# Turning the rows of two token blocks with VectorE and small DMAs instead of TensorE

**Profile.** The page is one execution under the profiler, slowest core; times in us unless marked ns, Lnnn a source line. Parts: engine busy times, 40 slices in busy tenths (PEclk is TensorE's granted clock), DMA queues, the critical chain, the costliest instruction groups (busy, mean ns, idle before and its releaser), DMA issues.

```text
span 701.1 us, 12308 instructions
## 1 busy us (share of the span) xinstructions
PE 691.5 (99%) x3536; PEld 564.6 (81%) x3537; DVE 361.2 (52%) x821; ACT 217.8 (31%) x511; POOL 444.6 (63%) x280
## 2 busy tenths in 40 slices
PE   8999999999999999999999999999999999999997
PEld 6777788888888888888887888888888888888885
DVE  6888522222343223442265755656555565565654
ACT  7899432223422225222251211122111211121111
POOL 8899879500004000059669989969994999976372
PEclk9999999999999999999999999999999999999999
DMA  7565494000003000053283698596887888867677
GB/s 237 184 210 219 143 324 186 1 0 1 1 0 121 1 0 0 0 207 108 82 324 105 208 310 259 205 314 214 263 277 239 271 273 266 269 191 216 201 246 256
DMA packets 70305, 121.49 MB, mean 173 GB/s; under 512 B 8320, under 2 KB 36096, under 8 KB 69760
## 3 DMA queue, kind: packets, MB, share of 16 engines
q1 hardware_dynamic: 28320, 63.66, 27.3%
q10 hardware_dynamic: 38112, 44.84, 19.1%
q0 software_dynamic: 3840, 12.59, 5.3%
HBM read 81.74 MB, written 39.32 MB: 173 GB/s over the span
## 4 chain that ended last, share of the span: by engine, by line
PE 93%; ACT 4%; DVE 1%; another core or an unknown queue 1%; issue 0%; POOL 0%; ACTq 0%; DVEq 0%; POOLq 0%
PE bank L1813 23%; PE bank L1768 23%; PE bank L1625 19%; PE bank L1677 19%; PE bank L1580 3%; ACT arena L863 3%; PE bank L1542 2%; PE bank L1571 2%; PE bank L1780 1%; PE bank L1699 1%; DVE arena L1133 1%; PE bank L1634 0%; DVE arena L1155 0%; PE bank L1692 0%; PE bank L1750 0%
## 5 line engine op out<-in xcount | busy, mean ns | idle before, releaser
L722 POOL TENSOR_TENSOR ring<-ring_raw,ring 128x2048 fp32r<-128x2048 f32 x32 | 147.7, 4617 | 2.5
L1813 PE MATMUL bank<-ring,hidT_hi 128*128 (+1 forms) x448 | 138.3, 390 | 0.0
L720 POOL TENSOR_TENSOR ring<-ring_raw,ones 128x2048 fp32r<-128x2048 f32 x32 | 115.3, 3605 | 30.3 <-DMA ring_raw<-in_moe_w 30.3
L781 POOL DMA_INDIRECT sorted_x<-y_rows,arena x24 | 23.6, 982 | 169.8 <-DVE arena L1272 163.4
L1768 PE MATMUL bank<-ring,xsT_hi 128*128 x464 | 124.3, 390 | 0.0
L1677 PE MATMUL bank<-gated_hi,w_out_sb 128*128 128x512 f32 x384 | 118.5, 390 | 0.0
L1768 PEld LDWEIGHTS bank<-ring,xsT_hi 128*128 128x128 f32 x464 | 87.0, 188 | 18.2 <-issue 0.3
L1206 DVE TENSOR_TENSOR bank<-bank,arena 128x512 f32<-128x512 f32 x48 | 33.6, 699 | 129.0 <-ACT arena L930 129.0
L1813 PEld LDWEIGHTS bank<-ring,hidT_hi 128*128 128x128 f32 x448 | 83.9, 188 | 17.3
L1813 PE MATMUL bank<-ring,hidT_lo 128*128 (+1 forms) x224 | 87.2, 389 | 0.0
L1677 PEld LDWEIGHTS bank<-gated_hi,w_out_sb 128*128 128x128 f32 x384 | 71.9, 188 | 14.8
(11 more groups left out here) (222 smaller groups left out, 1002.3 us busy)
## 6 DMA issues: line engine op xcount, KB each, us to landing
ring_raw<-in_moe_w SPq DMA_DIRECT2D x48, 512.0 KB, 5.6
hid_by_lane<-hid ACTq DMA_DIRECT2D x28, 512.0 KB, 3.8
hid_lanes<-hid_by_lane ACTq DMA_DIRECT2D x28, 512.0 KB
ring_raw<-in_moe_w SPq DMA_DIRECT2D x8, 1024.0 KB, 7.3
sorted_y<-ys ACTq DMA_DIRECT2D x30, 256.0 KB
xs<-sorted_x ACTq DMA_DIRECT2D x100, 64.0 KB
sorted_y<-zeros SPq DMA_DIRECT2D x1, 4864.0 KB, 25.7
arena<-in_k SPq DMA_DIRECT2D x7, 520.0 KB, 6.6
```

Of the source, the lines that this page charges most:

```text
L720: pool.tensor_tensor(hi, raw, one_like(raw), ALU.mult).then_inc(rounded, 1)
L722: ins = pool.tensor_tensor(lo, raw, hi.bitcast(F32), ALU.subtract)
L781: pool.indirect_dma_start(out=sorted_x[:, :], out_offset=bass.IndirectOffsetOnAxis(ap=row_at[k][:, kk:kk + 1], axis=0), in_=y_rows_all[:, ...
L1813: last = pe.matmul(bank[into][:, :], x[:, c * P:(c + 1) * P], ring[:, bass.ds(at * 2 * WE + (w + CH * FE + c * DM), DM)], start=c == 0 and ...
```

**Old kernel.**

| | before |
|---|---|
| median of 3 runs | 702.19 us (702.04 to 702.5) |
| span of the profiled execution | 701.1 us |
| PE busy | 691.5 us, 99% |
| DVE busy | 361.2 us, 52% |
| ACT busy | 217.8 us, 31% |
| POOL busy | 444.6 us, 63% |
| chain of waits, share of PE | 93% |

**Reference program.**

```python
x = attention(q, k, v)                      # (1536, 512)
h = x @ w_in                                # (1536, 2048)
x = (h - tanh(h)) @ w_out                   # (1536, 512)
noisy = x @ w_gate + log1p(exp(x @ w_noise)) * noise
top2 = two largest of the 8 in each row, softmax of the two as weights
out[token] = sum over its two experts of weight * (relu(x[token] @ w1[e]) @ w2[e])
```

**Modification.** For the first two token blocks TensorE no longer turns `x2T` and ScalarE no longer copies the turned rows. In their place VectorE does one transpose of 32x32 squares for each of the four feature chunks `c` of the block, into one of two buffers, after the hidden chunks 0, 1, 2 and 4 of the next block. SyncE issues 16 DMAs per feature chunk (64 per block), from SBUF to SBUF: each moves 32 partitions x 4 pieces of 128 bytes to the place where the rows belong. The buffers are used in turn, so VectorE's third and fourth transposes wait for the landing of the first and second chunk's DMAs. GpSimd's scatter waits for all 64 DMAs. The transpose of the logits on TensorE moves from behind the first hidden chunk to behind the second, and TensorE's wait for ScalarE's copies goes. The second buffer is the tile `zeros`, so VectorE first waits until the DMAs that fill DRAM with zeros are done. The third block is turned as before.

```diff
--- before.py
+++ after.py
@@ -63,7 +63,8 @@
     HALF = FC // 2
     CAP = TOK
     ROUTE_LOADS = 16 * (2 + NBLK)
-    LOOP_BANKS = (2, 3, 4, 5)
+    TURN_AT = (0, 1, 2, 4)
+    SPREAD = 16 * 4 * 4
     LAST_BANKS = (3, 4, 5, 0)
     QUAD = 4
     LANE = P // QUAD
@@ -259,6 +260,10 @@
         gated_hi = [place_at(f"gated_hi{u}", gated_at + 2 * u * BLK, [BLK], F32R) for u in range(G)]
         gated_lo = [place_at(f"gated_lo{u}", gated_at + (2 * u + 1) * BLK, [BLK], F32R) for u in range(G)]
         part([2 * G * BLK])
+
+
+        turned_rows = [part([TT + KB, SK]), zeros[:, :].rearrange("p (n r) -> p n r", r=SK)]
+        assert (TT + KB) * SK == BLK
 
 
         used[0] = behind_routing
@@ -425,6 +430,8 @@
         logits_out = sem("logits_out")
         y_turned = sem("y_turned")
         rows_out = sem("rows_out")
+        rows_turned = sem("rows_turned")
+        rows_landed = [sem(f"rows_landed{u}") for u in range(2)]
         logits_ready = sem("logits_ready")
         route_act = sem("route_act")
         route_dve = sem("route_dve")
@@ -592,6 +599,25 @@
                          zeros[:, None, :].to_broadcast([P, TILES - FILLED, DM])).then_inc(zero_filled, 16)
 
 
+            def spread_rows(blk, c):
+
+                sp.wait_ge(rows_turned, KB * blk + c + 1)
+                if c == 0 and blk > 0:
+
+                    sp.wait_ge(scattered, 16 * TOP * KB * blk)
+                for a in range(QUAD):
+                    for b in range(QUAD):
+                        lane = slice(b * LANE, (b + 1) * LANE)
+                        sp.dma_start(y_rows_all[a * LANE:(a + 1) * LANE, :, c * P + b * LANE:c * P + (b + 1) * LANE],
+                                     turned_rows[c % 2][lane, :, :].rearrange("s (k a) r -> s a k r", a=QUAD)[:, a, :, :]
+                                     ).then_inc(rows_landed[c % 2], 16)
+
+
+            for blk in range(NBLK - 1):
+                for c in range(CH):
+                    spread_rows(blk, c)
+
+
             def load_rows(at):
                 sp.dma_start(xs[:, :], sorted_x[bass.ds(at, P), :]).then_inc(xs_loaded, 16)
 
@@ -772,9 +798,10 @@
                         split_w_in(PAIRS + fc - 2)
 
 
-            def scatter(known, copied):
+            def scatter(known, *there):
                 pool.wait_ge(zero_filled, 32)
-                pool.wait_ge(rows_out, copied)
+                for rows_there, n in there:
+                    pool.wait_ge(rows_there, n)
                 pool.wait_ge(rows_ready, known)
                 for kk in range(KB):
                     for k in range(TOP):
@@ -783,13 +810,14 @@
                             in_=y_rows_all[:, kk, :], in_offset=None).then_inc(scattered, 16)
 
             with pool.Fori(1, NBLK) as blk:
-                scatter(pool.snap(pool.to_reg(blk + 0)), pool.snap(pool.to_reg(KB * blk)))
+                landed = pool.snap(pool.to_reg(SPREAD * 2 * blk))
+                scatter(pool.snap(pool.to_reg(blk + 0)), (rows_landed[0], landed), (rows_landed[1], landed))
 
             for j in range(4):
                 pool.wait_ge(first_loaded[j], 16)
                 splits += 1
                 split(*split_piece(0, j), splits, (None, up_split, None, down_split)[j])
-            scatter(NBLK, KB * NBLK)
+            scatter(NBLK, (rows_out, KB))
 
 
             for e in range(1, E):
@@ -945,9 +973,9 @@
                 act.wait_ge(routed, blk + 1)
                 act.copy(logits_row[:, :], logits_by_expert_t).then_inc(logits_out, 1)
 
-            def block_rows(blk, banks, order=range(KB)):
+            def block_rows(banks, order):
                 for kk in order:
-                    act.wait_ge(y_turned, blk * KB + kk + 1)
+                    act.wait_ge(y_turned, kk + 1)
                     act.copy(y_rows[kk], bank[banks[kk]][:, :]).then_inc(rows_out, 1)
 
             def block_logits(blk):
@@ -979,8 +1007,6 @@
                     if fc == 0:
                         block_routed(blk - 1)
                     block_round(blk, fc)
-                    if fc == 0:
-                        block_rows(blk - 1, LOOP_BANKS)
                     if fc == 1:
                         block_logits(blk - 1)
                     if fc == 3:
@@ -1052,7 +1078,7 @@
             block_routed(NBLK - 1)
             block_logits(NBLK - 1)
             block_ln(NBLK - 1)
-            block_rows(NBLK - 1, LAST_BANKS, (3, 0, 1, 2))
+            block_rows(LAST_BANKS, (3, 0, 1, 2))
 
             rows_turned_out(1, 1)
             act.wait_ge(first_half_ready, 1)
@@ -1216,6 +1242,15 @@
                     dve.tensor_copy(x2T[:, c, :], bank[2 + c][:, :]).then_inc(x2T_dve, 1)
 
 
+            def turn_block(blk, c):
+
+                if c >= 2:
+                    dve.wait_ge(rows_landed[c % 2], SPREAD * (2 * blk + c // 2))
+                if c % 2 == 0:
+                    dve.wait_ge(x2T_act, 2 * blk + c // 2 + 1)
+                dve.transpose(turned_rows[c % 2], x2T[:, c, :].rearrange("p (n s) -> p n s", s=SK)).then_inc(rows_turned, 1)
+
+
             steps = [0]
 
             def link(ins):
@@ -1299,12 +1334,15 @@
                     attn_out(PAIRS - 1, fc)
             dve.wait_ge(route_loaded, ROUTE_LOADS)
             dve.wait_ge(consts_ready, 8)
+            dve.wait_ge(zero_filled, 32)
             dve.tensor_copy(carry[:, 1, :], region[:, :]).then_inc(ranks_read, 1)
             with dve.Fori(1, NBLK) as blk:
                 block_out(blk - 1)
 
                 for fc in range(FC):
                     block_hidden(blk, fc)
+                    if fc in TURN_AT:
+                        turn_block(blk - 1, TURN_AT.index(fc))
                     if fc == 3:
                         route_noise(blk - 1)
                     if fc == 5:
@@ -1730,12 +1768,8 @@
 
                     if fc == 0:
                         route(blk - 1)
-                        for kk in range(KB):
-                            turn_tokens(kk, LOOP_BANKS)
+                    if fc == 1:
                         turn_logits(blk - 1)
-                    if fc == 2:
-
-                        pe.wait_ge(rows_out, KB * blk)
                     if fc == 7:
                         rank_tokens(blk - 1)
                     if fc >= 2:
@@ -1832,7 +1866,7 @@
             turn_tokens(3, LAST_BANKS)
             up_half(0, 0, 1, CH, first_half_ready)
 
-            pe.wait_ge(rows_out, KB * (NBLK - 1) + 1)
+            pe.wait_ge(rows_out, 1)
             turn_rows(1)
             up_half(0, 1, 0, 2)
             rank_tokens(NBLK - 1)
```

**After the run.** The kernel needs nearly the same time, 0.45% less.

| | before | after |
|---|---|---|
| median | 702.31 us (5 runs, 702.04 to 702.58) | 698.76 us (5 runs, 697.95 to 700.24) |
| span of the profiled execution | 701.1 us | 696.1 us |
| PE, DVE, ACT busy | 691.5, 361.2, 217.8 us | 687.6, 365.6, 214.5 us |

The ratio after to before is 0.9955, with a 95% interval of 0.9944 to 0.9967: 0.45% faster.

A forecast was written before the change was run, and what follows sets the result against it. Where the change acts, the prediction took TensorE, issuing matmuls back to back, to bound the kernel. It forecast 699.2 us: 702.2 less 3.6 for the transposes, plus 0.6 for small stalls; range 698.2 to 704.5 us.

The forecast's parts named there:

- Both groups go, so 3.6 us leave the path: TensorE, first two blocks: removing 16 transposes of 1.80 us per block takes 3.6 us off the path setting the end.
- VectorE's transpose takes about 1.15 us: VectorE, after the first hidden chunk at 173.00: one transpose takes about 1.15 us, so the first turned tile arrives near 174.2.
- At a pitch of 0.65 us the last of 16 is issued at 184.0 and lands at 186.9: SyncE, first block: 16 small DMAs per tile, landing 2.9 us after issue; VectorE's third transpose waits, ending at 188.0.
- The waits are hidden, or cost some tenths of a microsecond: Sixth hidden chunk: ready near 190.1, wanted by TensorE at 190.6; fourth transpose's margin under 1 us; tenths per block at most.
- The 0.6 us put aside for stalls: Whole kernel: 0.6 us added to the forecast time for small stalls.
- The other side: a longer pitch stalls TensorE: SyncE's issues: at 0.85 us pitch, 32 take 6.4 us more, stalling TensorE 5 to 6 us per block; about 710 us.

**Why the prediction was right, and where a term was off.**

The prediction was 699.2 us, 702.2 less 3.6 for TensorE's transposes plus 0.6 for small stalls; the change measured 698.76 us against 702.31, 0.9955 with an interval of 0.9944 to 0.9967. The mechanism was right: TensorE's time for the transposes is the gain, and the added work is hidden in the stage where it runs. That the sum came so near is partly luck, as two of its terms were off in opposite directions.

**The main cause.** TensorE sets the time in the token-block stage, and it was freed of 16 transposes in each of two blocks. With these transposes put back and all else of the change kept, the kernel took 702.5 us, the time of the kernel before (702.22 on the same chip; ratio 1.0007, interval 0.9995 to 1.0018). In the traces, TensorE's stretch between the first and the third block's routing was 179.16 us before, 175.84 after and 179.25 with the transposes back.

**"Both groups go, so 3.6 us leave the path."** Right in kind, too large by 0.3: the stretch became 3.32 us shorter. Before, the 16 transposes hold TensorE for 1.80 us from their first start to the next instruction, and the logits' transpose behind them for 0.03, 1.83 us together. Against that, the two hidden chunks up to the first projection take 5.73 us now, the logits' transpose between them included, and took 5.55 before: 1.83 - 0.18 = 1.65 us a block. Most of the 0.18 shows at the seams. Two matmuls of this stream usually start 0.23 us apart. The first one behind the logits' transpose was followed after 0.31 us before; now the first one behind the routing is followed after 0.34 and the first one behind the logits' transpose after 0.32. The seam behind short float32 matmuls used to be passed once, now twice.

**"VectorE's transpose takes about 1.15 us."** It took 0.70. The row that was used is for a transpose from SBUF to PSUM with a strided result; here both sides are SBUF and each row is contiguous. These two differences weren't separated by a run. The Trainium skill's page "VectorE: DVE Perf Modes", in the section on the errata, gives (N + 151)/0.96 ns for a float32 `tensor_tensor`, 691 ns at 512 elements. Taken as an estimate for this transpose of 512 elements it would have been nearer: the trace's 702 to 712 ns lie within 3.1% of it.

**"At a pitch of 0.65 us the last of 16 is issued at 184.0 and lands at 186.9."** The last of these 16 DMAs was issued at 183.4 and landed 3.2 us later, at 186.6, and VectorE's third transpose began at 186.71. Three differences nearly offset one another. The first DMA went out at 173.2 and not at 174.2 (0.44 us of that because this execution reached its routing earlier than that of the kernel before, and 0.45 by the faster transpose), the pitch was 0.68 us, and the landing took 3.2 us and not 2.9. The landing of 2.9 us was near by luck: most of these DMAs landed after 1.8 us, and in the second block, at a pitch of 0.64 us, the decisive one did too. Why the one in the first block took longer isn't shown.

**"The waits are hidden, or cost some tenths of a microsecond."** They cost nothing that a trace can show. VectorE stood 7.31 us in front of its third transpose, and the hidden chunk behind it was ready 0.9 us before TensorE wanted it (0.5 us in a second trace of the changed kernel). The forecast had 0.5 us there. For the fourth transpose it had under 1 us, and that was 2.2 us. With no transposes, no small DMAs and no waits for them, the same stretch took 175.85 us and the kernel 698.7 us. The 0.6 us put aside for stalls was the second term that was off, in the other direction than the first: it rested on no row, and nothing in the traces takes its place. So the sum came out 0.4 us from the measured one.

**The other side: a longer pitch stalls TensorE.** This mechanism is real, and the change stands close to it. With the first chunk's 16 DMAs of a block split into 32 halves, the kernel took 720.4 us: TensorE stood 8.77 and 7.34 us in front of the sixth hidden chunk. The price forecast for such a stall held only the wait; the two also cost 2.2 and 2.5 us at half clock behind them.

**What stays open.** The profiled spans differ by 5.0 us and not by 3.3. 0.4 us lies ahead of the first routing, and the stretch behind the third routing is 350.5 us after and 351.7 before. With TensorE's transposes put back it is 350.4, with nothing turned 351.2, so it doesn't follow the transposes, and with one trace of the kernel before it can't be said whether the change has any part in it. A second series of the changed kernel had a median of 700.18 us; its trace has the same 175.85 us stretch, but it reached the first routing 2.0 us later, with TensorE's clock at 0.83, 0.50 and 0.82 in the windows from 16 to 22 us, in the attention stage, which the change doesn't touch. Why the clock falls there in some executions isn't shown, nor why 7 of the 12 executions of the changed kernel are in the slower group (699.94 us and more) and none of the 6 with nothing turned.

**What to carry to other kernels.**

Where TensorE runs without gaps, the change is worth what TensorE stops doing, and here the added work was free in its stage because each of its waits ended before TensorE asked: write down for every wait when it ends and when the result is needed, since a VectorE wait of 7.31 us cost nothing here and one of 16.90 us cost 11. Price a shuffle done by many small DMAs of this kind by their number times the pitch of the issues (0.64 to 0.74 us on average over 16, in all traces), then add the landing of the last: DMAs of half the size had the same pitch. Add the time at half clock to the price of a long stall of TensorE: stalls of 8.77 and 7.34 us brought 2.2 and 2.5 us more.

**What the runs showed of the hardware.**

- Issuing a small DMA cost the same for half the pieces: the median issue on SyncE was 0.601 us for 128 pieces of 128 bytes (32 partitions x 4) and 0.595 us for 64 (16 partitions x 4). The median landing was 1.8 us behind the start of the issue in both. This isn't the issue time of every DMA: in the kernel before, SyncE issued loads of 2 KB of `v` in 0.295 us and loads of 384 KB in 0.328 us. What makes the small pieces dearer wasn't tested. The line of the DMAs in halves:

```profile
L614 SPq DMA_DIRECT2D y_rows<-arena x32: 587/595/1443, 174.4 to 195.6; - x32
```

  The Trainium skill's page "Perfetto Trace Analysis", in "Optimizing DMA Performance", calls this state DMA-bound on the sequencer: its track is solid DMA slices, and that window is the generation of descriptors and not the movement of data. The trace agrees, with issues back to back for 21.79 us while the DMA engines were busy for 8% of the time. That page names large descriptors as the remedy. No run here tried that: the halves kept their pieces at 128 bytes and had fewer of them in each DMA, which didn't make its issue shorter.

- TensorE's granted clock fell from 2.4 to 1.2 GHz while TensorE stood from 191.5 to 200.23 us: it was 1.00 from 192 to 194, 0.59 from 194 to 196 and 0.50 from 196 on. It stayed at 0.50 until 204 with work going on again, was 0.84 from 204 to 206, and then 1.00. The 12 matmuls in between took 4.89 us and not 2.72. The Trainium skill's page "TensorE: Matmul & The Clock Gate", in "What's actually happening", says that the throttled state is the default and that activity releases it. The trace agrees with the two levels.

- The clock also fell without a long stop. In the attention stage, with no gap of TensorE above 0.92 us, two windows of 2 us with 1.24 and 1.32 us of work were followed by 0.50 in one execution of the changed kernel, while 1.20 and 1.35 us in the kernel before, and 0.93 and 1.80 us in another execution of the changed kernel, kept 1.00. So the work in these two windows doesn't tell which execution falls. The two traced executions in which it fell reached the first routing at 171.78 and 172.40 us, the four others at 169.78 to 170.96. Between the two traces of the changed kernel this is 2.0 us, more than half of what the change gives.
